# Keys of heads 4 to 7 laid two batches further round the partitions, with a new plan of PSUM, of the lead-in and of the loads

### What is the reference?

```python
k_n = k / (np.linalg.norm(k, axis=-1, keepdims=True) + 1e-06)
state = np.zeros((B, H, D, D), dtype=np.float32)
for t in range(S):
    kt, vt, bt = (k_n[:, :, t], v[:, :, t], beta[:, :, t, None])
    y[:, :, t] = np.einsum('bhd,bhde->bhe', q[:, :, t], state)
    v_old = np.einsum('bhde,bhd->bhe', state, kt)
    state = state + bt[:, :, :, None] * np.einsum('bhd,bhe->bhde', kt, vt - v_old)
```

### What does the change do?

Heads 4 to 7 of the keys (and with them u and the masked scores) are stored two batches further round the partitions, so that batch b of those heads lies where batch b + 2 of the first four lies. The 16 matmuls of u and of y are ordered over four 64 by 64 quarters of TensorE in place of two, and write two PSUM banks. The Gram matmuls are cut from 8 of 48 by 128 to 16 of 48 by 64. The bank `mixed` is gone: old values and u go to `deep`, and y and its transposes to `kept`, which has two banks. The order of TensorE's stages is changed, the cross terms now come before the old values, and step 0 leaves out the products with the zero state. Loads of k are split in two, loads of q move to GpSimd's queue, and w2 comes in 32 pieces through SyncE's queue, two in each step from step 1 on. The core of the diff:

```diff
-    mixed = ctx.enter_context(nc.psum_tensor("mixed", [P, 512], F32))
-    kept = ctx.enter_context(nc.psum_tensor("kept", [P, 512], F32))
+    kept = ctx.enter_context(nc.psum_tensor("kept", [P, 2, 512], F32))
...
+    def place(p, b):
+
+        return b if p < HP // 2 else (b + 2) % B
+
...
+        pieces = [(e, f) for e in range(persistent["first_w2"], persistent["w2_sb"][0].shape[1])
+                  for f in range(persistent["w2_sb"][0].shape[2])]
         for g in range(FIRST - 2, NTILE):
             if (t := tile(g + LEAD + 3)) is not None:
                 if t >= RING_K:
                     sp.wait_ge(dS_full, t - RING_K + 1)
-                load(k_raw, RING_K, k, t, D, k_loaded)
-            if (t := tile(g + 4)) is not None:
-                if t >= RING_Q:
-                    sp.wait_ge(qT_full, t - RING_Q + 1)
-                load(q_raw, RING_Q, q, t, D, q_loaded)
+                for b in range(B):
+                    here = k[b].rearrange("h (s t) d -> s t h d", t=C)[t]
+                    for p in (0, HP // 2):
+                        own = slice(2 * p, 2 * p + H // 2)
+                        sp.dma_start(k_raw[part(place(p, b)), t % RING_K, own, 0:D], here[:, own, :]).then_inc(k_loaded[t % RING_K], 16)
             if (t := tile(g + 3)) is not None:
-                if t >= RING_V:
-                    sp.wait_ge(resid_ready, t - RING_V + 1)
+                if t == RING_V:
+                    sp.wait_ge(u_full, 1)
+                elif t > RING_V:
+                    sp.wait_ge(resid_ready, t - RING_V)
                 load(v_raw, RING_V, v, t, D, v_loaded)
+            if g >= 1:
+                for i in range(2 * g - 2, min(2 * g, len(pieces))):
+                    e, f = pieces[i]
+                    sp.dma_start(persistent["w2_sb"][0][:, e, f], w2[e].rearrange("(f p) n -> p f n", p=P)[:, f]).then_inc(
+                        persistent["w2_sb_loaded"][0], 16)
         sp.wait_ge(qT_full, NTILE)
         sp.wait_ge(join_full, NTILE)
         sp.wait_ge(early_ready, NTILE)
...
+            if (t := tile(g + 4)) is not None:
+                if t >= RING_Q:
+                    pool.wait_ge(qT_full, t - RING_Q + 1)
+                for b in range(B):
+                    here = q[b].rearrange("h (s t) d -> s t h d", t=C)[t]
+                    pool.dma_start(q_raw[part(b), t % RING_Q, :, 0:D], here).then_inc(q_loaded[t % RING_Q], 16)
+            if (t := tile(g + 1)) is not None:
+                pool.wait_ge(v_loaded[t % RING_V], 16 * B * (t // RING_V + 1))
+                pool.wait_ge(norm_ready, t // GROUP + 1)
+                own = v_raw[:, t % RING_V]
+                norms = norm_tok[t // GROUP % 2][:].rearrange("p (h a) -> p h a", a=GROUP)[:, :, t % GROUP]
+                nc.gpsimd.tensor_tensor(own, own, norms.unsqueeze(2).to_broadcast([P, H, D]), ALU.mult).then_inc(v_scaled, 1)
             if (t := tile(g + 1)) is not None:
                 pool.wait_ge(inv_tok_ready, t // GROUP + 1)
                 pool.wait_ge(join_full, t)
...
-            if 0 <= g < persistent["w2_sb"][0].shape[1] - persistent["first_w2"]:
-                e = persistent["first_w2"] + g
-                load_expert(pool, persistent["w2_sb"][0][:, e], w2, e, persistent["w2_sb_loaded"][0])
...
         both = [(h, c) for h in range(H) for c in range(2)]
+        quarters = [(h + up, c) for h in range(H // 2) for up in (0, H // 2) for c in range(2)]
+
+        def place_half(h, c):
+            return half(place(h // 2, 2 * c) // 2)
+
+        def own_bank(h):
+            return h // (H // 2), slice(h % (H // 2) * D, (h % (H // 2) + 1) * D)
 
...
             pe.wait_ge(state_ready, 2 * g + 2)
+            pe.wait_ge(m_ready, g + 1)
+            for p, b in pairs:
+                last = nc.tensor.matmul(deep[part(b), 2, two_heads(p)], k_t[:, g % RING_T, p, part(place(p, b))],
+                                        state[:, place(p, b), p, :], start=True, stop=True)
+            last.then_inc(kS_full, 1)
+
...
             for p, b in pairs:
-                last = nc.tensor.matmul(mixed[part(b), two_heads(p)], k_t[:, g % RING_T, p, part(b)], state[:, b, p, :],
-                                        start=True, stop=True)
-            last.then_inc(kS_full, 1)
-
-        def old_outputs(g):
-            if g > 0:
-                pe.wait_ge(x_ready, g)
-            for p, b in pairs:
-                nc.tensor.matmul(kept[part(b), two_heads(p)], q_t[:, g % 3, p, part(b)], state[:, b, p, :],
...
 
         def new_values(g):
-            pe.wait_ge(resid_ready, g + 1)
+            if g:
+                pe.wait_ge(resid_ready, g)
+            else:
+                pe.wait_ge(v_scaled, 1)
             pe.wait_ge(early_ready, g + 1)
             pe.wait_ge(join_ready, g + 1)
-            for h, c in both:
-                last = nc.tensor.matmul(mixed[half(c), own_heads(h)], whole_t[g % 2][half(c), h].rearrange("p b c -> p (b c)"),
-                                        resid[g % 2][half(c), h, :], start=True, stop=True)
+            pe.wait_ge(g_ready, done(g + LEAD))
+            values = resid[g % 2] if g else v_raw[:, 0]
+            for h, c in quarters:
+                up, own = own_bank(h)
+                last = nc.tensor.matmul(deep[place_half(h, c), up, own], whole_t[g % 2][half(c), h].rearrange("p b c -> p (b c)"),
+                                        values[half(c), h, :], start=True, stop=True)
             last.then_inc(u_full, 1)
 
         def state_change(g):
...
             last.then_inc(dS_full, 1)
 
         def outputs(g):
-            for h, c in both:
-                last = nc.tensor.matmul(kept[half(c), own_heads(h)], m_t[half(c), h, :], u[g % 2][half(c), h, :],
-                                        start=False, stop=True, skip_group_check=True)
+            for h, c in quarters:
+                up, own = own_bank(h)
+                keys = place_half(h, c)
+                last = nc.tensor.matmul(kept[half(c), up, own], m_t[keys, h, :], u[g % 2][keys, h, :],
+                                        start=(g == 0 and h % (H // 2) == 0), stop=True, skip_group_check=True)
             last.then_inc(y_full, 1)
...
-                last = nc.tensor.matmul(mixed[:, DM:DM + NS], x_turn[t % 2][:, f * P:(f + 1) * P], phi_sb[:, f, :],
+                last = nc.tensor.matmul(kept[:, 1, DM:DM + NS], x_turn[t % 2][:, f * P:(f + 1) * P], phi_sb[:, f, :],
                                         start=(f == 0), stop=(f == KD - 1))
             return last
 
-        def turned_outputs(t):
-            pe.wait_ge(x_ready, t + 1)
+        def turned_outputs(g, t):
+            pe.wait_ge(x_ready, done(g + 1))
             if t > 0:
                 pe.wait_ge(turn_ready, t)
                 logits(t - 1)
             for f in range(KD):
-                last = nc.tensor.transpose(mixed[:, f * P:(f + 1) * P], x_all[:, t, f * P:(f + 1) * P], ident)
+                last = nc.tensor.transpose(kept[:, 1, f * P:(f + 1) * P], x_all[:, t, f * P:(f + 1) * P], ident)
             last.then_inc(turn_full, 1)
...
                 p, par = divmod(h, 2)
                 rows = slice(par * SECOND, par * SECOND + D)
-                last = nc.tensor.matmul(deep[half(c), 2 + par, p * SECOND:(p + 1) * SECOND], k_t[rows, t % RING_T, p, half(c)],
+                keys = place_half(h, c)
+                last = nc.tensor.matmul(deep[keys, 2 + par, p * SECOND:(p + 1) * SECOND], k_t[rows, t % RING_T, p, keys],
                                         q_t[rows, t % 3, p, half(c)], start=True, stop=True)
...
+            for h, c in both:
                 p, par = divmod(h, 2)
-                own = k_t[par * SECOND:par * SECOND + D, t % RING_T, p, :]
-                last = nc.tensor.matmul(deep[:, gram_banks(t).start + par, p * P:(p + 1) * P], own, own, start=True, stop=True)
+                own = k_t[par * SECOND:par * SECOND + D, t % RING_T, p, place_half(h, c)]
+                last = nc.tensor.matmul(deep[half(c), gram_banks(t).start + par, p * SECOND:(p + 1) * SECOND], own, own,
+                                        start=True, stop=True)
             last.then_inc(g_full, 1)
...
         for g in range(FIRST, NTILE):
-            if g == 0:
+            if g == 1:
                 pe.wait_ge(phi_loaded, 16)
-            if g >= 0:
+            if g > 0:
+                if (t := tile(g + 1)) is not None:
+                    cross_terms(g, t)
                 old_values(g)
                 old_outputs(g)
-            if (t := tile(g + 1)) is not None:
-                cross_terms(g, t)
-            if g >= 0:
                 new_values(g)
-            if (t := tile(g + 1)) is not None:
+            elif g == 0:
+                new_values(g)
+                cross_terms(g, g + 1)
+            if g >= 0 and (t := tile(g + 1)) is not None:
                 join(g, t)
             if g >= 0:
                 state_change(g)
                 outputs(g)
```

(114 more changed lines are left out.)

2 lines of the change are left out of this document (removed).

### Where does the old version spend its time?

One profiled execution on the slowest core, in us unless ns is written; L12 is line 12 of the kernel. 1 busy time (PEld: TensorE's weight loads), 2 busy tenths in 40 slices (PEclk: granted clock), 3 DMA queues, 4 the chain that ended last, 5 costly groups with the idle time before them and its releaser, 6 DMA issues. The chain is left out here.

```text
span 611.7 us, 20077 instructions
## 1 busy us (share of the span) xinstructions
PE 557.3 (91%) x8543; PEld 498.8 (82%) x8543; DVE 339.0 (55%) x629; ACT 258.4 (42%) x572; POOL 98.2 (16%) x159
## 2 busy tenths in 40 slices
PE   5979889999999999999567885999999999999996
PEld 4769789999999999998323435998989989899896
DVE  0576546757777688443514266555555555555552
ACT  4644343545454533342202053444544544444442
POOL 9022241141323233240000050000000000000000
PEclk9968787999999999999595996999999999999999
DMA  6534766333343223207699920001010010100101
GB/s 106 97 65 123 166 151 142 71 53 67 56 69 65 43 43 52 36 14 277 229 395 338 342 71 1 1 1 53 0 51 0 0 51 0 51 0 0 51 2 51
DMA packets 94268, 51.78 MB, mean 85 GB/s; under 512 B 79856, under 2 KB 89392, under 8 KB 93808
## 3 DMA queue, kind: packets, MB, share of 16 engines
q1 hardware_dynamic: 91664, 44.06, 27.3%
q0 software_dynamic: 1984, 6.39, 3.4%
q10 hardware_dynamic: 544, 0.20, 0.1%
HBM read 45.91 MB, written 4.72 MB: 83 GB/s over the span
## 5 line engine op out<-in xcount | busy, mean ns | idle before, releaser
L941 PE MATMUL out_ps<-w_hi,g_hi 128*128 128x384 f32 x384 | 131.1, 341 | 6.7 <-DVE out_sb L994 4.9
L942 PE MATMUL out_ps<-w_lo,g_hi 128*128 128x384 f32 x384 | 130.5, 340 | 0.0
L943 PE MATMUL out_ps<-w_hi,g_lo 128*128 128x384 f32 x384 | 130.4, 340 | 0.0
L982 DVE TENSOR_TENSOR g_full<-leaked,h_ps 128x512 f32<-128x512 f32 x96 | 66.0, 688 | 100.5 <-ACT leaked L957 100.3
L957 ACT ACTIVATE leaked<-h_ps 128x512 f32<-128x512 f32 x96 | 57.5, 600 | 118.4 <-PE h_ps L930 118.4
L941 PEld LDWEIGHTS out_ps<-w_hi,g_hi 128*128 128x128 f32 x384 | 72.9, 190 | 9.1 <-ACT out_sb L968 5.3
L554 DVE TENSOR_TENSOR state<-state,deep 64x768 f32<-64x768 f32 x48 | 45.7, 952 | 57.1 <-PE deep L306 56.4
L942 PEld LDWEIGHTS out_ps<-w_lo,g_hi 128*128 128x128 f32 x384 | 72.9, 190 | 3.7
L943 PEld LDWEIGHTS out_ps<-w_hi,g_lo 128*128 128x128 f32 x384 | 72.9, 190 | 0.0
L987 DVE TENSOR_TENSOR g_lo<-g_full,g_hi 128x512 fp32r<-128x512 f32 x96 | 65.7, 684 | 0.2
L962 ACT CAST g_hi<-g_full 128x512 fp32r<-128x512 f32 x96 | 58.8, 612 | 0.6 <-DVE g_full L982 0.5
(11 more groups left out here) (121 smaller groups left out, 819.3 us busy)
## 6 DMA issues: line engine op xcount, KB each, us to landing
w<-in_moe_w_dram SPq DMA_DIRECT2D x12, 1536.0 KB, 12.8
w<-in_moe_w_dram POOLq DMA_DIRECT2D x4, 1536.0 KB, 9.2
k_raw<-in_k_dram SPq DMA_DIRECT2D x96, 48.0 KB, 2.3
q_raw<-in_q_dram SPq DMA_DIRECT2D x96, 48.0 KB, 2.2
v_raw<-in_v_dram SPq DMA_DIRECT2D x96, 48.0 KB, 2.3
out_dram<-out_sb SPq DMA_DIRECT2D x24, 192.0 KB, 1.9
w_in_sb<-in_moe_w_in_dram SPq DMA_DIRECT2D x1, 3072.0 KB, 10.1
w_out_sb<-in_moe_w_out_dram SPq DMA_DIRECT2D x4, 768.0 KB, 13.9
```

What stands on the lines that cost most here:

```text
L941: nc.tensor.matmul(out_ps[i][:, 0:DM], hi, w_hi[:, k, :], start=(k == 0), stop=False)
L942: nc.tensor.matmul(out_ps[i][:, 0:DM], hi, w_lo[:, k, :], start=False, stop=False)
L943: last = nc.tensor.matmul(out_ps[i][:, 0:DM], lo, w_hi[:, k, :], start=False, stop=(k == KF - 1))
L982: nc.vector.tensor_tensor(g_full[k % 2][:], leaked[k % 2][:], h_ps[k % SLOTS][:], ALU.max).then_inc(max_done, 1)
```

### How long did it take before?

| what | value |
|---|---|
| median of three runs | 616.79 us (616.57 to 619.02) |
| the profiled execution | 613.51 us, span 611.7 us |
| TensorE busy over the span | 557.3 us (91%) |
| VectorE busy | 339.0 us (55%) |
| ScalarE busy | 258.4 us (42%) |
| GpSimd busy | 98.2 us (16%) |
| first old values (L260) of the attention | start at 46.79 us |
| feed-forward output products (L941 to L943) | 131.1 + 130.5 + 130.4 us busy |

### Faster or slower?

New time over old: 1.064, so slower.

The changed kernel takes 654.47 us (median of 4 runs, 651.16 to 659.66) against 616.68 us before: the ratio is 1.064, with a 95% interval of 1.057 to 1.070. The change made the kernel 38 us slower. The profiled execution took 653.47 us with a span of 651.7 us. Where runs of one kernel spread by more than 1.5%, a ratio here counts only those near its fastest, while a median is of all.

A forecast was written before the change was run, and what follows sets the result against it. The prediction took TensorE to bound the attention's steady steps. From 616.8 us it took 20 (u and y), 7 (Grams) and 11 (w2) and added 8 (late masked scores, q issues): about 587 us, range 571 to 604.

The forecast's parts named there:

- u, y and the Grams take about 0.69 us over four quarters: Attention steps: u and y save 0.87 us in each of 23 steps, 20 us; Grams 0.47 us in 15, 7 us.
- TensorE sets the time, so what shortens its stages comes off the end: Attention's steady steps, 100 to 150 us: TensorE busy all 50 us, VectorE 35.63 us, so shorter TensorE stages shorten the kernel.
- About 8 us stand against it: masked scores late behind the norms, and loads of q on GpSimd: Shortened steps: VectorE's masked scores come late where it also forms norms, and GpSimd must issue q; about 8 us lost.
- The strongest way to a slower end is that new waits keep the clock near 0.74, near 630 us: TensorE idles often, clock stays near 0.74, 20 steps lengthen some 2 us each, end near 630 us; chance of slower 0.05.
- Spreading w2 over 16 steps gives back 11 us: From 60 to 100 us arriving w2 starves TensorE, losing 5.0 + 7.4 us; spreading it over 16 steps gains 11 us.
- The lead-in comes out even: Before the loop: ten tiles of half-sized k loads take 39 us, offset by shorter Grams and step 0's left-out products.

### Why was the prediction wrong?

The kernel became 38 us slower, 654.5 against 616.7 us, where 587 us were forecast. "The loop" below is the attention from the old values of step 1 to those of the last step; u and y are the two stages of TensorE that the change orders over four quarters of its array. The main cause: VectorE's masked scores come late, the old values now have to wait for them, as both use the bank `deep` since the change, and in the resulting gaps of TensorE (25.7 us of the loop in place of 4.5, single gaps up to 4.2 us) its granted clock falls to half, where it stays for some 114 us of the loop in place of some 18 (all but some 10 of the 114 us come behind these waits). The masked scores are late chiefly because GpSimd issues the loads of q (2.33 us per step, and before them a wait for a free buffer) before its four products, so that these run over VectorE's small instructions and stretch one of 0.2 us to 1.97 us. With the loads of q moved to the end of GpSimd's round, and nothing else, the kernel took 627.5 us; with the old values moved to another bank, so that they do not wait for the masked scores, 628.3 us; with both, 618.5 us, the level of before.

- "u, y and the Grams take about 0.69 us over four quarters": right. They took 0.68, 0.68 and 0.65 us at full clock, where they had taken 1.11, 1.14 and 1.16.
- "TensorE sets the time, so what shortens its stages comes off the end": this step failed. A TensorE that is busy all of the time shows that it is the first bound and not how near the second one is. The second was VectorE's chain. With both edits it is out of the way, and still, even in the fastest of ten executions (605.0 us), the steps from the fourth to the last took 180.6 us against 182.5 before, where the forecast has some 20 us less: TensorE stood 13.5 us more, mostly, by the trace, to wait for its own code (last section). With both edits and u and y back over two quarters the median was 609.0 us, with four quarters 618.5 us.
- "About 8 us stand against it: masked scores late behind the norms, and loads of q on GpSimd": the right places, wrongly priced. The gaps alone came to 21 us more, and the half clock behind them, by an estimate from the rows, to some 40 us more (a step of 13.9 us at half clock, of 8.15 us at full clock). The 8 us held no term for the clock. Nor were the norms themselves the point: with the norms split over two steps but GpSimd left as it was, the kernel still took 645.4 us, since a step of the solve was then held for 1.95 us in their place.
- "The strongest way to a slower end is that new waits keep the clock near 0.74, near 630 us", with a chance of 5% for slower: this is what happened, and the end was 24 us later still. The loop's mean clock was 0.78. The chance was far too low; the rows of before held the warning, since there a starved stretch had also gone with a low clock (0.83 and 0.74 from 60 to 100 us).
- "Spreading w2 over 16 steps gives back 11 us": in line with the runs, though never tried alone. From step 1 to step 4 the changed kernel took 29.0 us and, with both edits, 28.2 us (63.62 to 91.86), against 42.2 us before (57.63 to 99.79), where three undisturbed steps of 10.24 us (140.86 to 151.10) make 30.7. The reason given, that the arriving w2 starves TensorE, is not shown: in the kernel before TensorE stood there 2.29 and 1.77 us at blocks of its own code (64.00 and 86.75 us) and then ran at half clock for 6.8 and 10.2 us. Whether the traffic of w2 held up the code was not tested.
- "The lead-in comes out even": it became 5.3 us longer. SyncE took 40.8 us for the 80 halved loads of ten tiles of k, as the price per issue had said, but the first four tiles were needed long before the tenth: the first batch reached VectorE at 26.95 us in place of 21.19. The bound was laid at the last tile and the need was at the fourth. This reading is from the two traces; no run undid it.

The Trainium skill, page "SBUF — State Buffer", section "Who interferes with whom", says that a VectorE instruction with two SBUF inputs contends with a GpSimd instruction that reads SBUF; its section "SBUF: two separate sides" says that whichever of the two starts first gets the shared pair of ports for its whole instruction, while the other fully blocks. The trace agrees and goes further: VectorE's instruction of 0.19 us, begun just after a GpSimd product, was held for 1.97 us, through three GpSimd products in a row, not one. The Trainium skill's page "TensorE: Matmul & The Clock Gate", section "A second HAM failure mode: psum-queue depth-cycling", tells of a kernel in which TensorE "micro-idles between MM groups frequently enough that HAM oscillates" (HAM is its name for what sets the clock). The loop here agrees in that the clock fell after gaps, with a mean of 0.78 beside 25.7 us of them; that it then stayed at half from 250 to 290 us, with TensorE busy throughout, goes beyond that sentence.

### What carries over to other kernels?

Before an engine's stages are shortened, work out how soon the next engine's chain would stop it, in the step with the most work and not in the mean: here VectorE was busy for 71% of the time on average (35.63 of 50 us before the change) and after it made TensorE wait before the old values in 11 of 23 steps. A gap of TensorE has to be priced with the clock that may follow it, which here cost, by the estimate above, about twice the gaps themselves. A load or a product that is moved on GpSimd moves its collisions with VectorE too, so look at which small instructions its work will then lie over.

### What did the runs show of the hardware that had not been expected?

- VectorE's instructions on 128x32 elements, 0.2 us long, took up to 1.97 us while GpSimd ran products back to back; they ended when the third of them ended. While GpSimd issued loads, VectorE's instructions mostly kept their usual length (0.18 to 0.35 us, in the changed kernel from 239.7 to 240.8 us), but the last one before the products took 0.77 us for 0.18.
- In the changed kernel the granted clock stayed at 0.50 from 245 to 290 us, although TensorE was busy for 5.00 of each 5.00 us from 250 us on. In another place it came back far sooner: 0.63 from 152 to 153 us, behind a gap of 3.19 us, and 1.00 from 156 us on. What ends such a stretch was not found.
- With both edits (old values in another bank, loads of q at the end of GpSimd's round), ten executions of the same kernel differ by 26.8 us, roughly with their mean clock: 0.953 in the fastest, 0.901 in the slowest, 0.889 at the least.
- Halving a load did not halve its issue: 0.51 us on average for 24 KB in the lead-in, 0.49 us for 48 KB before.
- With both edits, TensorE stood in the middle of stages for 0.2 to 1.7 us at a time with nothing in the profile to wait for, 12.4 us in 19 gaps between 64 and 270 us (4.1 us in two gaps before the change). All 21 lie at one place in the count of its instructions, modulo 256, to within one, and each ends 1.2 to 1.6 us after a packet of 16 KB on the DMA queue of kind "instruction", which brought 51 packets in that loop, one for each 256 of its 13,016 TensorE instructions. The reading is that TensorE waited for its code; most blocks came without such a gap, and what makes one late was not found.
